# Ten groups of TensorE work in a pair of heads instead of twelve: the scores of step 3 behind those of step 2, the later weighted sums together

### Which function is being tuned?

```python
scores = scale * np.matmul(q, k.transpose(0, 1, 3, 2))      # (4, 8, 576, 576), blocks of 64
scores = np.where(block_i >= block_j, scores, -1e9)
attn = softmax(scores)
x = np.matmul(attn, v)                                     # -> (2304, 512)
h = x @ w_in                                               # 512 -> 2048
x = (h - np.tanh(h)) @ w_out                               # 2048 -> 512
# then: x + gate * expert(x), one expert of 8 a token, where x @ w_skip > 0
```

### Which lines change?

On TensorE, from pair 1 on, the scores of step 3 are issued right behind those of step 2, and the two groups of later sums of the pair before (`weigh_many` with parts 2 to 4, `weigh_few`) stand together between the turns of step 0 and those of step 1. In pair 0, which has no sums, the order stays. On ScalarE the copy `many_x` moves from behind the exponentials of step 2 to behind `first_out(u, 1)`, just ahead of `few_x`. VectorE, GpSimd and the transfers keep their order.

```diff
@@ ScalarE
                 exp(u, 2)
-                if u > 0:
-                    many_x(u - 1)
                 first_out(u, 0)
                 exp(u, 3)
                 first_out(u, 1)
                 if u > 0:
+                    many_x(u - 1)
                     few_x(u - 1)
@@ TensorE
                 if u > 0:
-                    weigh_many(u - 1, (2, 3, 4))
+                    score(u, 3)
                 turn_first(u, 0)
                 turn_second(u, 0)
-                score(u, 3)
-                if u > 0:
+                if u == 0:
+                    score(u, 3)
+                else:
+                    weigh_many(u - 1, (2, 3, 4))
                     weigh_few(u - 1)
                 turn_first(u, 1)
                 turn_second(u, 1)
```

### Where does the old version spend its time?

One profiled execution on the slowest core, in us unless ns is written; L12 is line 12 of the kernel. 1 busy time (PEld: TensorE's weight loads), 2 busy tenths in 40 slices (PEclk: granted clock), 3 DMA queues, 4 the chain that ended last, 5 costly groups with the idle time before them and its releaser, 6 DMA issues.

```text
span 788.5 us, 14905 instructions
## 1 busy us (share of the span) xinstructions
PE 772.7 (98%) x4600; PEld 605.7 (77%) x4601; DVE 500.2 (63%) x1238; ACT 296.3 (38%) x738; POOL 248.7 (32%) x305
## 2 busy tenths in 40 slices
PE   6999999999999999999999999999999999999996
PEld 3556555655888888888888888889998888888885
DVE  5788788876443367665676566754558465666653
ACT  4777676765110220113101221012227164554642
POOL 4766767676860000002000200002221323333333
PEclk9999999999999999999999999999999999999999
DMA  9253444421337410001000010000172476565563
GB/s 197 63 118 89 98 108 119 102 60 39 109 67 2 102 73 0 1 1 54 0 0 0 0 54 1 0 1 1 54 202 79 125 252 207 198 201 196 177 223 139
DMA packets 88154, 69.27 MB, mean 88 GB/s; under 512 B 66962, under 2 KB 66962, under 8 KB 88104
## 3 DMA queue, kind: packets, MB, share of 16 engines
q1 hardware_dynamic: 83192, 62.93, 30.0%
q0 software_dynamic: 3696, 5.38, 2.1%
q10 hardware_dynamic: 1216, 0.30, 0.2%
HBM read 62.97 MB, written 8.84 MB: 91 GB/s over the span
## 4 chain that ended last, share of the span: by engine, by line
PE 73%; DMA 14%; issue 5%; DVE 3%; POOL 2%; POOLq 1%; ACT 0%; SPq 0%; DVEq 0%
PE psum L1382 49%; DMA xg<-out_dram,rec_next 7%; PE psum L1330 7%; PE psum L1352 6%; PE psum L1301 6%; DMA out_dram<-y_rows,rec_now 4%; PE psum L1283 2%; DMA out_dram<-y_rows,rec_early 2%; PE psum L1429 1%; DVE neg_max L914 1%; POOL rec_next L641 1%; PE psum L1490 1%; DVE we L1227 1%; PE psum L1433 1%; POOLq L395 0%
## 5 line engine op out<-in xcount | busy, mean ns | idle before, releaser
L812 ACT ACTIVATE g<-psum 128x512 f32<-128x512 f32 (+1 forms) x80 | 44.5, 556 | 306.8 <-PE psum L1382 306.8
L1114 DVE TENSOR_TENSOR g<-psum,g 128x512 f32<-128x512 f32 (+1 forms) x80 | 51.1, 638 | 157.5 <-ACT g L812 157.3
L596 POOL DMA_INDIRECT lists<-rec,slot_i x18 | 19.2, 1069 | 331.0 <-DVE slot_i L1052 327.1
L571 POOL TENSOR_SCALAR probs<-probs,row_inv 128x384 f32<-128x384 f32 (+2 forms) x96 | 99.0, 1042 | 54.9 <-DVE row_inv L921 54.9
L1382 PE MATMUL psum<-x_hi,wi_hi 128*128 128x512 f32 x256 | 100.1, 391 | 0.0
L1382 PE MATMUL psum<-x_hi,wi_lo 128*128 128x512 f32 x256 | 99.7, 389 | 0.0
L1382 PE MATMUL psum<-x_lo,wi_hi 128*128 128x512 f32 (+1 forms) x256 | 99.6, 389 | 0.0
L714 ACT ACTIVATE probs<-psum,neg_max 128x576 f32<-128x576 f32 (+2 forms) x144 | 74.6, 527 | 33.8 <-DVE neg_max L914 32.4
L1144 DVE TENSOR_TENSOR we<-w_half,we x96 | 59.0, 685 | 33.5 <-ACT we L696 33.5
L696 ACT ACTIVATE we<-w_half (+1 forms) x112 | 60.1, 620 | 31.1 <-PE psum L1581 27.8
L914 DVE TENSOR_REDUCE neg_max<-psum 128x1 f32<-128x576 f32 (+2 forms) x144 | 63.0, 484 | 13.6 <-PE psum L1330 13.6
(11 more groups left out here) (237 smaller groups left out, 1491.7 us busy)
## 6 DMA issues: line engine op xcount, KB each, us to landing
w_half<-in_moe_w_dram SPq DMA_DIRECT2D x64, 512.0 KB, 4.2
out_dram<-x_rows SPq DMA_DIRECT2D x18, 256.0 KB, 2.1
q_rows<-in_q_dram SPq DMA_DIRECT2D x30, 144.0 KB, 3.0
k_rows<-in_k_dram SPq DMA_DIRECT2D x30, 144.0 KB, 3.2
v_rows<-in_v_dram SPq DMA_DIRECT2D x32, 128.0 KB, 2.3
w_raw<-in_moe_w_in_dram SPq DMA_DIRECT2D x16, 256.0 KB, 3.6
w_raw<-in_moe_w_out_dram SPq DMA_DIRECT2D x16, 256.0 KB, 2.5
wide_x<-w_rows SPq DMA_DIRECT2D x4, 256.0 KB, 5.4
```

Of the source, the lines that this page charges most:

```text
L571: pool.tensor_scalar(p, p, row_inv[:, j, m:m + 1], None, ALU.mult).then_inc(short_normed, 1)
L1114: dve.tensor_tensor(g_f, h_at(f, first, last), g_f, ALU.subtract).then_inc(g_done, 1)
```

### How long did it take before?

| | before |
|---|---|
| median of 3 runs | 791.15 us |
| profiled execution, its span | 790.21 us, 788.5 us |
| TensorE busy | 772.7 us, 98% of the span |
| VectorE, ScalarE, GpSimd busy | 500.2, 296.3, 248.7 us |
| TensorE waiting, 25 to 195 us (attention) | 1.3 us in all (3 waits) |
| GpSimd's division of block 6, 128x448 | 1700 ns mean, 15 instructions |
| granted TensorE clock | 0.998 |

### What was expected?

Attention was taken as bound by TensorE's issue order; two group changes saved at 0.15 to 0.18 us each give 0.3 to 0.36 us a pair, 4.5 to 5.4 us over 15 pairs: 786.7 us, range 784.8 to 789.8.

### Did it help?

About level: a run takes 0.35% less time than it did.

The changed kernel takes 788.5 us (median of 11 runs) against 791.25 us: the ratio is 0.9965, with a 95% interval of 0.9956 to 0.9973, that is 2.8 us less. Forecast were 786.7 us and a gain of 4.5 to 5.4 us. The time lies in the range, in its slower half, and the gain is a little over half of what was summed.

The account below looks back on a forecast made before the run.

Parts of the forecast that it names:

- What bounds the kernel: Attention: bound by TensorE's issue order, waits 1.3 us over 16 pairs; a pair costs its twelve groups start to start.
- The scores: Scores of steps 2 and 3 joined on TensorE: 704 columns should take about 1.32 us instead of 1.50.
- The sums: Short weighted sums put behind the other sums on TensorE: should also save about 0.18 us.
- The race with GpSimd: GpSimd's step 2 division has nearly nothing spare; VectorE's 0.34 us gap closes, so it starts 0.3 us sooner.
- The cap: Gain limited by GpSimd's division of step 2: near 0.35 to 0.4 us a pair.
- The way to slower: On TensorE, new neighbours of transposes cost more and the late copy holds up ScalarE: 794 us; chance of slower 0.07.

### Why was the prediction right in its direction and too large in its gain?

**What bounds the kernel.** The prediction held that attention is bound by TensorE's order of issue, with nearly no waits, so that a pair costs what its groups cost from start to start. Right: a pair fell from 11.16 to 10.99 us, and that is exactly what the joined scores gained. (It gave the waits, 1.3 us, for all 16 pairs; they are counted from 25 us on and leave pair 0 out, which has waits of its own and which the change leaves as it is.)

**The scores.** It fitted 1.6 ns a column and 0.18 us beside them to the two groups of scores, and expected 1.32 us for both together. They take 1.33 us, 0.17 less than the 1.50 of before. Right to a hundredth.

**The sums: the step that failed.** It carried the same 0.18 us over to the weighted sums, because the short ones (0.80 us for 384 columns) fitted the slope, and expected as much from putting them behind the long ones. They gained 0.00: 1.27 + 0.80 = 2.07 us before, 2.07 after. That the measured 788.5 us still lies in the forecast range of 784.8 to 789.8 us is owed to the width of the range and not to this term: the loss that the prediction allowed for was one to a race with GpSimd, which took nothing. The fixed part is the price not of a group but of a change of tile shape on TensorE. The long sums end with a chunk of only 64 keys, a 64x64 product behind 128x64 ones. Before, that chunk was followed by transposes, a change that was due anyway. Joined, it is followed by the short sums, 128x64 again, so one change went at the group's edge and one came inside. That is the main cause of the measured 2.8 us where 4.5 to 5.4 were forecast, and the runs show it. With only the sums joined the kernel's pair took 11.16 us, as before. With that chunk made 128 rows high by zero rows of v, the new order's sums fell to 1.78 us and its pair to 10.69 us, 784.7 us in all. With the short sums merely put first, so that the odd chunk stands at the edge again, the sums took 1.92 us and the pair 10.84. The starts show the price in place: padding brings the odd chunk from 0.26 to 0.12 us and the chunk ahead of it from 0.42 to 0.32.

**Had the sums had one shape, the forecast would have held.** With the chunk at full height in both orders, the pair goes from 11.01 to 10.69 us by the change, 0.32 us, in the 0.3 to 0.36 that was forecast for it. With the 64x64 chunk it is 0.17. The whole times of the two kernels with the padded chunk, 789.7 us in the old order and 784.7 in the new, lie 5.0 us apart, but their intervals are wide.

**It could be read beforehand.** In the kernel before, the last pair already had its sums together, outside the stretch that the prediction looked at:

```profile
190.57 2.15 PE L1352 MATMUL psum<-pt,v_rows 128*64 128x320 f32 x20
192.65 0.50 PE L1382 MATMUL psum<-x_hi,wi_hi 128*128 128x512 f32 x1
```

192.65 - 190.57 = 2.08 us, the sum of the two groups apart, for the very group that the change makes in every pair. And the long sums alone gave the hint: 1.27 us for 576 columns leave 0.35 us beside 1.6 ns a column, twice the 0.18 of the short ones. By the slope of the scores they hold two fixed prices, one of them inside.

The rule behind it is in the Trainium skill, "TensorEngine Tiling (Array Packing)", Tiling Modes, Key Properties: "Changing tiling mode (not just tile) drains the TensorE". The traces agree as far as the shape goes: 0.14 to 0.17 us is lost at one such change here, and nothing where two groups of one shape meet. That it is a draining they do not show.

**The race with GpSimd.** The prediction saw that GpSimd's division of step 2 had nearly nothing to spare and that VectorE's idle 0.34 us would close and move it forward. Right: the division started 0.42 us sooner within the pair, and no wait for it appeared in the repeating pairs. The cap that it put on the gain for this reason, 0.35 to 0.4 us a pair, was too low: with the new order and the padded chunk a pair is 0.46 us shorter than before (10.69 us), and TensorE still waits for GpSimd only in the last pair.

**The way to slower.** It was that scores followed directly by transposes, and transposes by sums, might cost more than the changes that they replace. They don't: the turns of step 0 take 1.03 us from start to start in both kernels, those of step 1 0.70. ScalarE's later copy of the sums held up nobody either: the kernel with only the sums joined has it too, and its pair is that of before.

**What the traces leave out.** 15 pairs of 0.17 us are 2.5 us, and the end of attention came 2.1 us sooner in the profiled execution (TensorE begins the rest of the dense layer at 190.55 instead of 192.65 us). There, pair 0, which the change leaves as it is, let the scores of step 2 of pair 1 begin 0.36 us later, at 24.73 instead of 24.37 us. In the six profiled executions that moment lay between 24.31 and 25.27 us; no experiment was made on it.

### What carries over to other kernels?

Before joining two groups of matmuls to save a switch, list the tile shape of every product on both sides and inside. What was paid for here is each change of shape, and a short last chunk (64 of 128 rows) in the middle of a group paid it twice. Put the odd chunk at the edge next to a change that is due anyway, or pad it with zero rows, which cost nothing here, as the columns stayed the same. And look for a place where the kernel already does what the change will do everywhere: it has the answer measured.

### What did the runs show of the hardware that was not expected?

A product with 64 rows of keys is no cheaper than one with 128 rows over as many columns, but changing to it and back costs TensorE about 0.15 us each: 20 instructions over the same columns took 2.07 us with one such chunk inside and 1.78 us with none. Of each 0.15 us about 0.10 falls on the last product before the change and 0.05 on the first one behind it.

Not every label in the trace that differs is such a change. Eight transposes take 1.03 us from start to start with one labelled 128*64 among seven of 128*128 (step 0, 113.98 to 115.01), and as much when all eight are 128*128 (step 2, here of the kernel after):

```profile
118.97 0.66 PE L1300 MATMUL psum<-ident,probs 128*128 128x128 f32 x4
119.47 0.60 PE L1300 MATMUL psum<-swap,probs 128*128 128x128 f32 x4
...
120.00 0.76 PE L1329 MATMUL psum<-kt,qt 64*64 64x320 f32 x8
```

And transposes of 96 rows between those of 128 pay nothing that can be seen: two of them take 0.17 us from start to start (112.00 to 112.17, after), against 0.22 us for the two of 128 that follow (112.17 to 112.39):

```profile
112.00 0.33 PE L1282 MATMUL psum<-ident,k_rows 96*128 96x96 f32 x2
112.17 0.38 PE L1300 MATMUL psum<-swap,probs 128*128 128x128 f32 x2
112.39 0.33 PE L1282 MATMUL psum<-ident,q_rows 96*128 96x96 f32 x2
```

So the sums' 128x64 is a change from the transposes and the single 128*64 transpose is not: both stretches of eight pay the 0.10 us once, at their last transpose, whatever its label. What sets the two apart, the use of both halves of the columns by the two heads for one, was not tried.
